# A convolution and MLP kernel on one core: x turned in 32x32 blocks by VectorE and carried through DRAM instead of transposed on TensorE

## The chip, the cores and the metric

The kernel runs on one core of one Trainium2 chip. Time is device microseconds from start to end of the program; lower is better. Besides the timed runs there is one profiled execution, from which all rows below come. The engines are TensorE (PE; its weight loads are shown as PEld), VectorE (DVE), ScalarE (ACT), GpSimd (POOL) and SyncE (SP, which here only issues DMAs). Each runs its own instructions in order and waits on semaphores for the others.

## The reference, cut to what matters

```python
# attention: 7 softmax weights per token and head, over the last 7 tokens
w = np.exp(w - max(w)); w = w / (sum(w) + 1e-9)      # weight_gen: (4, 4096, 8, 7)
x_unf = x_pad[:, idx, :].reshape(B, S, 7, 8, 24)      # x: (4, 4096, 192), 6 zero tokens ahead
attn = np.einsum('bshk,bskhg->bshg', w, x_unf)        # 16384 tokens x 192
# MLP
h = attn @ w_in                                       # (192, 2048)
g = s * np.maximum(h, 0) ** 2 + b
out = g @ w_out                                       # (2048, 192), float32
```

## The kernel before, in words

Each of the 128 partitions owns 128 consecutive tokens. The work goes in 32 steps; step i handles tokens 4i to 4i+3 of every partition, which is N = 512 tokens. All engines walk the steps in order. There is no planner: the order of the work on each engine is the order in which the code is written, and a wait stands wherever a semaphore is named.

**Float32 by parts.** TensorE multiplies in a rounded format (fp32r). So every operand is held as a high part (a rounded copy) and a low part (what the rounding lost), and each product is done in three passes: high by high, high by low, low by high. Somebody must make the two parts of everything that TensorE reads.

**The attention ("taps").** For step i+1, `taps` on VectorE multiplies 7 shifted views of `x_in` by the softmax weights (L548) and adds the products into `acc` (L563): 7 products and 6 sums of 128x768 elements. The last sum is written as two pieces, `attn_a` (the first 128 of 192 channels, L566) and `attn_b` (the last 64, L567).

**The turn.** TensorE needs channels on partitions. In the second product of step i, TensorE transposes `attn_a` (8 small transposes, L724) and `attn_b` (4, L730) into PSUM. ScalarE then writes the high parts into `xT1` and `xT2` (L360, L365, and L368 for a second copy of the 64 channels), VectorE the low parts (`lo_of_attn`, L588, L598, L602). Only then may TensorE start step i+1.

**First product.** Per step there are NG = 4 groups g, each of 4 tiles of 128 hidden units. `first_product(i, g)` is 36 matmuls (L801), two at a time on the two row halves of the array. They fill four PSUM banks, in two pairs q = 2g and q = 2g+1.

**Squares and parts of g.** For each pair q (8 in a step) ScalarE does `relu` (L382) and `square` (L386), 128x1024 each. Then the high part: for even q by ScalarE (`hi_of_g`, L393), for odd q by VectorE (a CAST, L613). Then VectorE subtracts for the low part (L620). On VectorE this is `split_g(i, q)`. Only two buffers `r` exist, so relu of pair q waits for the split of pair q-2.

**Second product.** `second_product(i, g)` is 64 matmuls (L828 and L837). Its first wait for the parts of pair 2g stands ahead of tile j = 0, and that for pair 2g+1 ahead of tile j = 2. TensorE's order in a step is first(i,0), second(i-1,3), first(i,1), second(i,0), first(i,2), second(i,1), first(i,3), second(i,2). The transposes stand inside second(i,2).

**Output.** ScalarE evacuates the sums once per step (L409), GpSimd adds two halves and the bias (L337, L342) and SyncE stores the 4 tokens with one DMA (L243). SyncE also loads the weights and x of step i+2.

**VectorE's order in a step before:** `lo_of_attn(i)`, first half of the softmax for i+1, split(i-1,6), split(i-1,7), rest of the softmax, tap 0, split(i,0), tap 1, split(i,1), taps 2 to 4, split(i,2), split(i,3), taps 5 and 6 with the last sum, split(i,4), split(i,5). Steps 0, 1 and the last are written out separately; the others are in a loop.

The functions that the change touches:

## Time and profile before

| | us |
|---|---|
| median of 3 runs | 1154.13 (1153.81 to 1157.73) |
| the profiled execution's own time | 1154.27 |
| its span in the trace | 1152.0 |
| TensorE busy | 1137.4 |
| VectorE busy | 900.9 |
| ScalarE busy | 771.3 |
| GpSimd busy | 125.8 |
| DMA queues, mean | 46 GB/s |

The span is the time between the first and the last thing recorded; 2.27 us of the execution's own time lie outside it. The granted TensorE clock is shown as full (1.00) in every slice. A busy time is a sum over the whole program: it does not tell at which point in a step an engine is late. A line of the timeline gives the start, the duration, the engine and line, and what is written from what; if the engine sat idle before, the idle time and what ended it stand in brackets.

### The profile page before, as it was taken

Reading aid. Unit: us, or ns where it says so; the run is one execution under the profiler, and the core shown is the slowest. Engines: PE = TensorE matmul, PEld = TensorE weight load, DVE = VectorE, ACT = ScalarE, POOL = GpSimd, SP = SyncE. Lnnn points to the kernel's source line nnn. Section 1 sums busy time; section 2 is a strip of 40 time slices with the busy share of each in tenths; the row PEclk is TensorE's granted clock in tenths of the full one; section 3 lists DMA queues with packets and bytes.
Section 4 is the critical chain, followed back from the end, with each engine's and each line's share of the span. In section 5 each row is a group of like instructions: output and inputs, shape, how many; then the busy total and the mean of one; then the engine's idle time right before and its main releaser. Section 6 shows DMA issues by size and latency. Waiting matters only on the chain.

```text
span 1152.0 us, 32222 instructions
## 1 busy us (share of the span) xinstructions
PE 1137.4 (99%) x13288; PEld 1056.5 (92%) x13288; DVE 900.9 (78%) x1163; ACT 771.3 (67%) x844; POOL 125.8 (11%) x80
## 2 busy tenths in 40 slices
PE   6999999999999999999999999999999999999998
PEld 5899999999999999999999999999999999999997
DVE  8878877779777788777797777977778877779744
ACT  6776776667666667766676666667666766666674
POOL 2110011110111100111101111011111011110111
PEclk9999999999999999999999999999999999999999
DMA  9301111101111011110011110111101111101000
GB/s 251 60 33 40 52 52 52 31 21 52 52 52 52 14 38 52 52 52 22 29 52 52 52 52 14 38 52 52 52 18 34 52 52 52 50 15 38 14 14 29
DMA packets 20495, 52.98 MB, mean 46 GB/s; under 512 B 2338, under 2 KB 11697, under 8 KB 20477
## 3 DMA queue, kind: packets, MB, share of 16 engines
q1 hardware_dynamic: 18373, 50.57, 13.1%
q0 software_dynamic: 1984, 1.87, 1.0%
q10 hardware_dynamic: 120, 0.28, 0.1%
q8 instruction: 14, 0.23, 0.1%
q14 instruction: 4, 0.03, 0.0%
HBM read 39.83 MB, written 12.58 MB: 45 GB/s over the span
## 4 chain that ended last, share of the span: by engine, by line
PE 97%; DVE 1%; ACT 1%; DMA 0%; SPq 0%; issue 0%; DVEq 0%
PE hp L801 46%; PE op L828 35%; PE op L837 16%; PE hp L724 1%; DMA x_in<-in_x 0%; ACT r L382 0%; PE hp L730 0%; DVE g_lo L620 0%; PE op L740 0%; ACT r L386 0%; PE op L746 0%; SPq L198 0%; DVE out_sb L636 0%; ACT xT L360 0%; DVE out_sums L632 0%
## 5 line engine op out<-in xcount | busy, mean ns | idle before, releaser
L828 PE MATMUL op<-wo,g_hi 64*128 64x384 f32 x4096 | 599.2, 357 | 0.3 <-DVE g_lo L620 0.2
L837 PE MATMUL op<-wo,g_lo 64*128 64x192 f32 x4096 | 528.1, 247 | 0.0
L801 PE MATMUL hp<-xT,w_hi 64*128 64x512 f32 x3072 | 485.4, 390 | 2.3 <-DVE xT L588 0.9
L382 ACT ACTIVATE r<-hp 128x1024 f32<-128x1024 f32 x256 | 257.6, 1019 | 329.2 <-PE hp L801 329.2
L837 PEld LDWEIGHTS op<-wo,g_lo 64*128 64x128 f32 x4096 | 406.2, 188 | 4.4
L828 PEld LDWEIGHTS op<-wo,g_hi 64*128 64x128 f32 x4096 | 399.4, 184 | 5.3 <-DVE g_lo L620 0.7
L620 DVE TENSOR_TENSOR g_lo<-r,g_hi 128x1024 fp32r<-128x1024 f32 x256 | 313.1, 1224 | 33.1 <-ACT g_hi L393 25.6
L801 PEld LDWEIGHTS hp<-xT,w_hi 64*128 64x128 f32 x3072 | 289.8, 184 | 48.3 <-issue 1.3
L801 PE MATMUL hp<-xT,w_lo 64*128 64x512 f32 x1536 | 309.1, 391 | 0.0
L386 ACT ACTIVATE r<-r 128x1024 f32<-128x1024 f32 x256 | 271.0, 1059 | 6.1
L548 DVE TENSOR_TENSOR tap<-x_in,w_soft 128x768 f32<-128x768 f32 x186 | 177.5, 954 | 3.2
L801 PEld LDWEIGHTS hp<-xT,w_lo 64*128 64x128 f32 x1536 | 150.1, 184 | 25.0
L337 POOL TENSOR_TENSOR out_sums<-out_sums 128x768 f32<-128x768 f32 x31 | 57.4, 1853 | 976.5 <-DVE g_lo L620 976.5
L563 DVE TENSOR_TENSOR acc<-acc,tap 128x768 f32<-128x768 f32 x155 | 147.5, 951 | 0.0
L588 DVE TENSOR_TENSOR xT<-hp,xT 128x512 fp32r<-128x512 f32 x31 | 21.5, 692 | 158.4 <-ACT xT L360 158.4
L393 ACT ACTIVATE g_hi<-r 128x1024 fp32r<-128x1024 f32 x126 | 133.8, 1062 | 8.4
L613 DVE CAST g_hi<-r 128x1024 fp32r<-128x1024 f32 x125 | 86.4, 691 | 25.0 <-ACT r L386 23.3
L342 POOL TENSOR_TENSOR out_sb<-out_sums,bias 128x768 f32<-128x768 f32 x31 | 57.4, 1851 | 4.4
L409 ACT ACTIVATE out_sums<-op,s_col 128x1536 f32<-128x1536 f32 x31 | 47.5, 1531 | 0.0
L548 DVE TENSOR_TENSOR acc<-x_in,w_soft 128x768 f32<-128x768 f32 x31 | 29.7, 958 | 6.3 <-DVE w_soft L512 6.3
L598 DVE TENSOR_TENSOR xT<-hp,xT 64x256 fp32r<-64x256 f32 x62 | 26.1, 421 | 0.4
L360 ACT ACTIVATE xT<-hp 128x512 fp32r<-128x512 f32 x31 | 18.6, 599 | 11.0 <-PE hp L724 11.0
(53 smaller groups left out, 273.7 us busy)
## 6 DMA issues: line engine op xcount, KB each, us to landing
x_in<-in_x SPq DMA_DIRECT2D x30, 960.0 KB, 4.9
out<-out_sb SPq DMA_DIRECT2D x31, 384.0 KB, 2.3
w_in<-in_weight_gen SPq DMA_DIRECT2D x32, 112.0 KB, 2.0
wo_raw<-in_moe_w_out SPq DMA_DIRECT2D x4, 384.0 KB, 7.3
wo_sums<-in_moe_w_out POOLq DMA_DIRECT2D x4, 384.0 KB, 6.9
w_raw<-in_moe_w_in SPq DMA_DIRECT2D x4, 256.0 KB, 5.4
x_in<-in_x SPq DMA_DIRECT2D x1, 768.0 KB, 6.0
w_raw<-in_moe_w_in SPq DMA_DIRECT2D x8, 64.0 KB, 5.1
```

The costliest lines, as they stand in the source:

```text
L337: nc.gpsimd.tensor_tensor(out_sums[:, :, 0:D], out_sums[:, :, 0:D], out_sums[:, :, D:2 * D], ALU.add).then_inc(out_added, 1)
L342: nc.gpsimd.tensor_tensor(out_sb[:, :, :], out_sums[:, :, 0:D], bias[:, :].unsqueeze(1).to_broadcast([P, STEP, D]), ALU.add).then_inc(out_ ...
L382: nc.scalar.activation(r[:, b, :], hp[:, PAIR * b:PAIR * (b + 1), :], ACT.Relu).then_inc(relu_done, 1)
L386: nc.scalar.activation(r[:, q % 2, :], r[:, q % 2, :], ACT.Square).then_inc(square_done, 1)
L393: nc.scalar.activation(g_hi[:, q // 2 % 2, 0:PAIR, :], r[:, 0, :].rearrange("p (f n) -> p f n", f=PAIR), ACT.Copy).then_inc(g_hi_even_read ...
L548: nc.vector.tensor_tensor(product.rearrange("p t (h g) -> p t h g", h=H), x_in[:, parity, k:k + STEP, :].rearrange("p t (h g) -> p t h g", ...
L563: nc.vector.tensor_tensor(acc[:, :, :], acc[:, :, :], tap[:, k % 2, :, :], ALU.add).then_inc(sum_ready, 1)
L613: nc.vector.tensor_copy(g_hi[:, buf, tiles, :], pair).then_inc(g_hi_odd_ready, 1)
L620: nc.vector.tensor_tensor(g_lo[:, buf, tiles, :], pair, g_hi[:, buf, tiles, :].bitcast(F32), ALU.subtract).then_inc(g_lo_ready, 1)
L801: mm = nc.tensor.matmul(hp[:, j, :], w, xt, start=start, stop=stop)
L828: nc.tensor.matmul(op[:, t, 0:2 * D], g_hi[rows[h], g % 2, j, t * P:(t + 1) * P], wo[rows[h], k, :, :].rearrange("p a d -> p (a d)"), star ...
L837: mm = nc.tensor.matmul(op[:, t, 0:D], g_lo[rows[h], g % 2, j, t * P:(t + 1) * P], wo[rows[h], k, 0, :], start=False, stop=(k == FT - 1 an ...
```

## The change

For x of steps 3 to 31 the turn no longer runs on TensorE. `taps` now writes all six sums into `acc` (the last one whole). Then `parts_of_x` on VectorE turns `acc` in 32x32 blocks (STREAM_TRANSPOSE, 128x768), copies the result into a high part and subtracts for a low part. SyncE writes the parts into a DRAM scratch `x_bounce` with four DMAs, one for each 32 partitions (`bounce`). GpSimd waits until they have landed, does one tiny addition, and issues three DMAs that read the scratch into one of two buffers each of `xT1s` and `xT2s` (`load_xT`). TensorE waits for these at the start of the step. The columns of xT now come in another order (for each 32 partitions, 4 tokens of 32), so each output tile holds one quarter of the partitions with 4 tokens each, and a step is stored with four DMAs instead of one. The last step's stores are eight, six issued by SyncE and two by ScalarE.

ScalarE loses its part of the turn (L360 to L368), VectorE loses `lo_of_attn`. VectorE's order changes too: the softmax of a step and its tap 0 are done one step earlier, and the other taps all stand ahead of split(i,2). GpSimd's additions wait for tap 0 of a later step. The x of steps 0 to 2 is still turned by TensorE. Several buffers now share one array `scratch` (r, out_sums, out_sb, x_blocks, attn_a, first_taps).

```diff
+        turn = sb("turn", [P, 1])
+        x_parts = sb("x_parts", [P, 2, BLOCKS, STEP, Q], F32R)
+        xT1s = sb("xT1s", [P, 2, 2, N], F32R)
+        xT2s = sb("xT2s", [P, 2, 2, N], F32R)
+        x_bounce = nc.dram_tensor("x_bounce", [2 * D, N], F32, kind="Internal")
...
             def store(i):
                 sp.wait_ge(out_ready, i + 1)
-                sp.dma_start(out_rows[:, bass.ds(i * (STEP * row), STEP * row)], out_sb[:, :, :]).then_inc(out_stored, FETCH)
+                for t in range(STEP):
+                    sp.dma_start(quarter_rows[:, :, bass.ds(i * (STEP * row) + t * row, row)],
+                                 out_sb[t * Q:(t + 1) * Q, :, :]).then_inc(out_stored, FETCH)
+            def bounce(n, parity):
+                sp.wait_ge(x_parts_ready, n - BY_PE + 1)
+                for q in range(P // Q):
+                    sp.dma_start(x_bounce[:, q * P:(q + 1) * P].rearrange("(b j) c -> j b c", j=Q),
+                                 x_parts[q * Q:(q + 1) * Q, :, :, :, :].rearrange("j a f t i -> j (a f) (t i)").bitcast(F32)
+                                 ).then_inc(x_bounced, FETCH)
...
+            with sp.Fori(0, (STEPS - 8) // 2) as j:
+                loads(2 * j + 4, 0)
+                bounce(2 * j + 5, 1)
+                store(2 * j + 3)
...
# GpSimd
+            def load_xT(n, parity):
+                pool.wait_ge(x_bounced, (P // Q) * FETCH * (n - BY_PE + 1))
+                nc.gpsimd.tensor_tensor(turn[:, :], ones[:, 0:1], ones[:, 0:1], ALU.add).then_inc(xT_turn, 1)
+                by_part = x_bounce[:, :].rearrange("(a d) c -> d a c", a=2)
+                pool.dma_start(xT1s[:, parity, :, :], by_part[0:P, :, :]).then_inc(xT_loaded[parity], FETCH)
+                for h in range(2):
+                    pool.dma_start(xT2s[h * D2:(h + 1) * D2, parity, :, :], by_part[P:D, :, :]).then_inc(xT_loaded[parity], FETCH)
...
# ScalarE, in step()
-                if not last:
-                    exp_weights(i + 1)
...
+                    if q == 4 and weights:
+                        exp_weights(i + 2)
...
-                hi_of_attn_a(i + 1)
-                hi_of_attn_b(i + 1)
+                if second:
+                    hi_of_attn_a(2)
+                    hi_of_attn_b(2)
...
# VectorE
+            def parts_of_x(n, first=False):
+                dve.wait_ge(sum_ready, (K - 1) * n)
+                if not first:
+                    dve.wait_ge(x_parts_ready, n - BY_PE)
+                nc.vector.transpose(x_blocks[:, :, :, :].rearrange("p t f i -> p (t f i)"),
+                                    acc[:, :, :].rearrange("p t d -> p (t d)")).then_inc(x_blocks_ready, 1)
+                dve.wait_ge(x_blocks_ready, n - BY_PE + 1)
+                if not first:
+                    dve.wait_ge(x_bounced, (P // Q) * FETCH * (n - BY_PE))
+                by_block = x_blocks[:, :, :, :].rearrange("p t f i -> p f t i")
+                nc.vector.tensor_copy(x_parts[:, 0, :, :, :], by_block).then_inc(x_high_ready, 1)
+                dve.wait_ge(x_high_ready, n - BY_PE + 1)
+                nc.vector.tensor_tensor(x_parts[:, 1, :, :, :], by_block, x_parts[:, 0, :, :, :].bitcast(F32),
+                                        ALU.subtract).then_inc(x_parts_ready, 1)
...
+            def third_step():
+                lo_of_attn(2)
+                split_g(1, PAIRS - 2)
+                split_g(1, PAIRS - 1)
+                taps(3, 1, range(1, 4), 2 * FETCH)
+                split_g(2, 0)
+                split_g(2, 1)
+                taps(3, 1, range(4, 5), 2 * FETCH)
+                split_g(2, 2)
+                taps(3, 1, range(5, K), 2 * FETCH)
+                split_g(2, 3)
+                parts_of_x(3, first=True)
...
+            def step(i, parity, x_count, weights=True, last=False):
+                split_g(i - 1, PAIRS - 2)
+                split_g(i - 1, PAIRS - 1)
                 if not last:
+                    taps(i + 1, parity, range(1, 4), x_count)
                 split_g(i, 0)
                 split_g(i, 1)
                 if not last:
+                    taps(i + 1, parity, range(4, K), x_count)
+                    parts_of_x(i + 1)
                 split_g(i, 2)
                 split_g(i, 3)
+                if weights:
+                    shift_weights(i + 2)
                 split_g(i, 4)
+                if weights:
+                    normalise_weights(i + 2)
                 split_g(i, 5)
+                if weights:
+                    taps(i + 2, 1 - parity, range(0, 1), x_count)
...
# TensorE
+                    if n == 0 and g == 0 and not by_pe:
+                        pe.wait_ge(xT_loaded[parity], 3 * FETCH * xT_loads)
...
+            with pe.Fori(1, STEPS // 2 - 1) as j:
+                step(2 * j + 1, parity=1, xT_loads=j)
+                step(2 * j + 2, parity=0, xT_loads=j)
```

How the instructions move is best seen in the compiled order. First VectorE, in the loop, from the last taps ahead of split(i,2) to the end of split(i,3). Before, with the third and the fourth product of this piece (taps 3 and 4), each followed by a sum; REGISTER_ALU rows compute a semaphore's value or carry a wait:

```order
L563 TENSOR_TENSOR acc<-acc,tap 128x768 [waits sum_ready,tap_ready]
L547 REGISTER_ALU
L548 TENSOR_TENSOR tap<-x_in,w_soft 128x768 [waits sum_ready]
L559 REGISTER_ALU
L563 TENSOR_TENSOR acc<-acc,tap 128x768 [waits sum_ready,tap_ready]
L608 REGISTER_ALU
L619 REGISTER_ALU [waits g_used,square_done]
L620 TENSOR_TENSOR g_lo<-r,g_hi 128x1024 [waits g_hi_even_ready]
L608 REGISTER_ALU
L613 CAST g_hi<-r 128x1024 [waits g_used,square_done]
L620 TENSOR_TENSOR g_lo<-r,g_hi 128x1024 [waits g_hi_odd_ready]
```

And now, from the seventh tap's sum on (the products of taps 4, 5 and 6 stand ahead of it; `scratch` is r in the rows with g_hi, and x_blocks in those with acc and x_parts):

```order
L648 REGISTER_ALU
L650 REGISTER_ALU [waits tap_ready]
L652 TENSOR_TENSOR acc<-acc,tap 128x768 [waits sum_ready]
L660 REGISTER_ALU
L662 REGISTER_ALU [waits sum_ready]
L663 STREAM_TRANSPOSE scratch<-acc 128x768 [waits x_parts_ready]
L667 REGISTER_ALU [waits x_blocks_ready]
L669 CAST x_parts<-scratch 128x768 [waits x_bounced]
L671 TENSOR_TENSOR x_parts<-scratch,x_parts 128x768 [waits x_high_ready]
L712 REGISTER_ALU
L723 REGISTER_ALU [waits g_used,square_done]
L724 TENSOR_TENSOR g_lo<-scratch,g_hi 128x1024 [waits g_hi_even_ready]
```

What moved: between the tap sums and the split of pair 2 there now stand one more sum, the STREAM_TRANSPOSE, the CAST into x_parts and the subtraction.

Second, TensorE inside the second product of step i, group 2. Before:

```order
L832 REGISTER_ALU
L833 REGISTER_ALU [waits sum_ready]
L837 MATMUL op<-wo,g_lo 128x192 [waits relu_done]
L837 MATMUL op<-wo,g_lo 128x192
L724 MATMUL hp<-ident,attn_a 128x64 x8
L730 MATMUL hp<-ident,attn_b 128x64 x4
L828 MATMUL op<-wo,g_hi 128x384 [waits op_bank_left]
L828 MATMUL op<-wo,g_hi 128x384
L837 MATMUL op<-wo,g_lo 128x192 x2
```

The two rows with `ident` and the waits for `sum_ready` and `relu_done` ahead of them are gone in the loop of the new kernel; the L828 and L837 rows around them stay. In exchange the step's first matmul waits for the loaded x. At the start of a step before:

```order
L801 MATMUL hp<-xT,w_hi 128x512 [waits relu_done,t_lo_ready]
L801 MATMUL hp<-xT,w_hi 128x512 x3
L801 MATMUL hp<-xT,w_lo 128x512 x2
L801 MATMUL hp<-xT,w_hi 128x512 [waits t_lo_both_ready,t_hi_both_ready]
L801 MATMUL hp<-xT,w_hi 128x512 x3
L801 MATMUL hp<-xT,w_lo 128x512 x2
```

and now, where xT1s and xT2s are the buffers filled by DMA:

```order
L918 ISA
L940 MATMUL hp<-xT1s,w_hi 128x512 [waits xT_loaded_even,relu_done]
L940 MATMUL hp<-xT1s,w_hi 128x512 x3
L940 MATMUL hp<-xT1s,w_lo 128x512 x2
L940 MATMUL hp<-xT2s,w_hi 128x512 x4
L940 MATMUL hp<-xT2s,w_lo 128x512 x2
```

The waits for the high and low parts have become one wait, ahead of the first matmul and not ahead of the seventh.

Third, GpSimd's loop. Before, one step:

```order
L336 ISA [waits out_sums_ready]
L337 TENSOR_TENSOR out_sums<-out_sums 128x4x192 [waits g_lo_ready]
L340 REGISTER_ALU
L342 TENSOR_TENSOR out_sb<-out_sums,bias 128x768 [waits out_added,out_stored]
L346 REGISTER_ALU
L346 COMPARE_AND_BRANCH
```

and now one of the two steps of its loop (`scratch` is out_sums and out_sb here):

```order
L397 ISA [waits out_sums_ready]
L398 TENSOR_TENSOR scratch<-scratch 128x4x192 [waits tap_ready]
L401 REGISTER_ALU
L403 TENSOR_TENSOR scratch<-scratch,bias 128x768 [waits out_added,out_stored]
L407 REGISTER_ALU
L408 TENSOR_TENSOR turn<-ones 128x1 [waits x_bounced]
L410 DMA xT1s<-x_bounce 128x2x512
L412 DMA xT2s<-x_bounce 64x2x512 x2
```

The addition of the turn tile carries the wait for the landed scratch, and three DMAs stand behind it, ahead of the next step's additions.

## Rows read from the trace of the kernel before

**Rows 1.** The page, parts 1 and 4: busy time by engine; shares of the last chain

```profile
PE 1137.4 (99%) x13288; PEld 1056.5 (92%) x13288; DVE 900.9 (78%) x1163; ACT 771.3 (67%) x844; POOL 125.8 (11%) x80
...
PE 97%; DVE 1%; ACT 1%; DMA 0%; SPq 0%; issue 0%; DVEq 0%
```

**Rows 2.** Busy time in one step of the loop (from, to, length; each engine's busy time)

```profile
578.69:613.98 35.29, 35.29 (x416) 32.73 (x414) 27.96 (x37) 23.86 (x27) 3.70 (x2) 1.00 0.12 42
```

**Rows 3.** Timeline of TensorE (start us, length, line, operands, number of merged instructions)

```profile
576.05 0.41 PE L724 MATMUL hp<-ident,attn_a 64*128 64x64 f32 x8
...
576.40 0.42 PE L828 MATMUL op<-wo,g_hi 64*128 64x384 f32 x2
...
578.75 0.64 PE L801 MATMUL hp<-xT,w_hi 64*128 64x512 f32 x4
...
596.19 0.65 PE L801 MATMUL hp<-xT,w_hi 64*128 64x512 f32 x4
...
614.03 0.64 PE L801 MATMUL hp<-xT,w_hi 64*128 64x512 f32 x4
```

**Rows 4.** Instructions of line L724, TensorE

```profile
L724 PE MATMUL hp<-ident,attn_a x248: 213/222/225, 46.6 to 1105.5; 64*128 64x64 f32 x124
```

**Rows 5.** The waits: engine and line, what it waited for, total us, times, longest

```profile
ACT r L382 <- PE hp L801: 329.2, 126, 3.5
```

**Rows 6.** Timeline of VectorE in one step

```profile
588.56 1.23 DVE L620 TENSOR_TENSOR g_lo<-r,g_hi 128x1024 fp32r<-128x1024 f32 x1
589.71 0.95 DVE L548 TENSOR_TENSOR tap<-x_in,w_soft 128x768 f32<-128x768 f32 x1
...
595.17 1.22 DVE L620 TENSOR_TENSOR g_lo<-r,g_hi 128x1024 fp32r<-128x1024 f32 x1
596.40 0.70 DVE L613 CAST g_hi<-r 128x1024 fp32r<-128x1024 f32 x1
597.13 1.23 DVE L620 TENSOR_TENSOR g_lo<-r,g_hi 128x1024 fp32r<-128x1024 f32 x1
...
601.00 0.95 DVE L563 TENSOR_TENSOR acc<-acc,tap 128x768 f32<-128x768 f32 x1
602.08 0.69 DVE L566 TENSOR_TENSOR attn_a<-acc,tap 128x512 f32<-128x512 f32 x1
```

**Rows 7.** Timeline of ScalarE and of TensorE's weight loads in that step

```profile
582.50 1.03 ACT L382 ACTIVATE r<-hp 128x1024 f32<-128x1024 f32 x1 [1.77 <-PE hp L801]
...
586.74 1.06 ACT L386 ACTIVATE r<-r 128x1024 f32<-128x1024 f32 x1
...
600.81 0.19 PEld L828 LDWEIGHTS op<-wo,g_hi 64*128 64x128 f32 x2
```

**Rows 8.** Groups by line and shape (count, busy us, mean ns)

```profile
L563 DVE TENSOR_TENSOR acc<-acc,tap 128x768 f32<-128x768 f32 x155 | 147.5, 951 | 0.0
...
L613 DVE CAST g_hi<-r 128x1024 fp32r<-128x1024 f32 x125 | 86.4, 691 | 25.0 <-ACT r L386 23.3 <-PE op L837 1.4
...
L602 DVE CAST xT<-xT 64x512 fp32r<-64x512 f32 x31 | 13.1, 421 | 1.1
```

**Rows 9.** DMA issues by line (count, KB each, median us from issue to landing)

```profile
wo_sums<-in_moe_w_out POOLq DMA_DIRECT2D x4, 384.0 KB, 6.9
...
w_raw<-in_moe_w_in SPq DMA_DIRECT2D x8, 64.0 KB, 5.1
...
out<-out_sb SPq DMA_DIRECT2D x2, 192.0 KB, 1.9
...
wo_sums<-wo_sums POOLq DMA_DIRECT2D x1, 192.0 KB, 3.0
```

**Rows 10.** Group by line and shape: GpSimd issuing a DMA

```profile
L313 POOL DMA_DIRECT2D wo_sums<-in_moe_w_out x3 | 3.8, 1275 | 17.9 <-DMA wo_sums<-in_moe_w_out 17.9
```

**Rows 11.** Timeline of the SyncE queue, at the start and at the end

```profile
1.75 1.81 SPq L198 DMA_DIRECT2D x_in<-in_x  x4
...
1148.55 1.51 SPq L249 DMA_DIRECT2D out<-out_sb  x2
```

## What the change will do, predicted before it was run

> **What bounds the kernel now.** I read the page first: TensorE is busy 99% of the span and 97% of the chain that ended last is its matmuls [rows 1]. So a microsecond taken from TensorE's stream is a microsecond of the kernel, if nobody else becomes late. Then one step by windows: it lasts 35.29 us, TensorE is busy in all of it, VectorE in 27.96, ScalarE in 23.86 [rows 2]. VectorE has 7.3 us of room in a step, but that is a sum; where the room lies decides here. Then the waits: the large one of ScalarE is for TensorE's first product (329.2 us) [rows 5], while TensorE itself waits for nobody in the loop. Last, I laid the timelines of VectorE, ScalarE and TensorE of one step side by side [rows 3, 6, 7]. There the reader is to see two times: when the low part of pair 3 is finished, and when TensorE wants it.
>
> **What goes from TensorE.** The 12 small transposes stand between two matmul groups. From one first product to the one two groups on takes 596.19 - 578.75 = 17.44 us without them, and 614.03 - 596.19 = 17.84 with them [rows 3]: 0.40 us a step. (The matmul behind them starts 0.35 after the first of them, and the rest is a slower start.) L724 has 248 matmuls, 8 a step, so 31 steps have them [rows 4]. Steps 1 and 2 keep them, 29 lose them: 29 x 0.40 = 11.6 us less. The turn's work on ScalarE goes as well and gives nothing by itself, since ScalarE waits for TensorE anyway.
>
> **What comes onto VectorE, and where.** In the loop the split of pairs 2 and 3 now stands behind taps 4 to 6, the turn, the copy and the subtraction. Before, the low part of pair 1 starts at 588.56 and the next tap at 589.71. Six operations follow (three products, three sums), and the low part of pair 2 starts at 595.17, the cast of pair 3 at 596.40 and its low part at 597.13, done at 597.13 + 1.23 = 598.36 [rows 6]. TensorE loads the first weights of that pair (tile j = 2 of the second product of group 1) at 600.81 [rows 7]. The slack is 600.81 - 598.36 = 2.45 us.
>
> After the change the same six operations stand there (products 4, 5, 6 and sums 3, 4, 5). Independent operations overlap by 0.08 us (588.56 + 1.23 against 589.71); one that needs the result of the one ahead starts 0.03 after it (596.40 + 0.70 against 597.13) or, with waits on several values, 0.13 after it (601.00 + 0.95 against 602.08) [rows 6]. So there is added:
> - a seventh tap operation, sum 6: 0.08 + 0.03 + 0.95 = 1.06, with 0.951 of L563 [rows 8];
> - the turn: 0.13 + T;
> - the copy: 0.12 + C (its wait is of the same kind);
> - the subtraction, 128x768 like L563: 0.03 + 0.95, and 0.08 less for the overlap with the low part behind it.
>
> That is 1.06 + 0.13 + 0.12 + 0.90 = 2.21, plus T + C.
>
> C: the same operation took 691 ns for 1024 elements and 421 ns for 512 [rows 8], so 0.56 us for 768. If the strided read costs it its speed, it is 0.95, like L563 of that size. T: no row shows a block transpose. From below it is 0.56, the copy's rate; it can't be less, for it moves as many elements as that copy. From above I take two passes of a 768-element operation, 1.90. It handles 768 elements from one array to another, nearest to L563, so I take T = 0.95.
>
> The Trainium skill (Vector Engine (DVE) Microarchitecture Reference, section 3.8, The reshape front-end and per-opcode configuration) says that the transpose is pipelined to one element per cycle per lane. No run here shows that yet; by it T would be that of a plain pass, and the sum would stay as it is. By the two-pass bound the sum would be 27 us more.
>
> So the low part of pair 3 is late by 2.21 + 0.95 + 0.56 - 2.45 = 1.27 us, and TensorE stands still for that long at tile j = 2 of the step's sixth product. Is it paid once, or in every step? VectorE's start of this piece hangs on ScalarE: the cast of pair 1 follows its square (586.74 + 1.06), which follows the relu of pair 0, which sat idle 1.77 us until TensorE's first product released it at 582.50 [rows 7]. TensorE needs a fixed 600.81 - 582.50 = 18.31 us from that release to the load of pair 3's weights, and the other two engines a fixed 19.58. Both clocks start anew with every step. So it is paid in each of steps 3 to 30: 28 x 1.27 = 35.6 us. Earlier work on VectorE doesn't help, since the piece can't start before the square.
>
> Step 2 is written out in another order: only tap 4 stands ahead of split 2, and taps 5 and 6 (five operations) ahead of the cast of pair 3; there split 2 waits for ScalarE's high part, and I work out about 1.3 us late by the same durations. Its x for step 3 leaves later as well (the turn stands behind split 3), which may cost 0.4. Together 1.7.
>
> **The way through DRAM.** In the loop the parts of x are done at 595.17 + 3.72 + 0.08 = 598.97 in this step's times. Four issues by SyncE at 1.81/4 = 0.45 each make 1.8 [rows 11]; 192 KB landed in 1.9 [rows 9]; GpSimd needs 1.28 for an issue [rows 10], three make 3.8; 192 KB issued by GpSimd landed in 3.0 [rows 9]. In all 10.5, so x lies there at 609.5. TensorE wants it at 614.03 - 0.40 + 1.27 = 614.9. There are 5.4 us to spare, so I cost it at nothing. SyncE's waiting for the parts holds back the store of a step and the loads behind it; these have a whole step. GpSimd's additions start behind tap 0, when VectorE has nothing to do until the end of a step, and ScalarE wants their buffer only after the second pair of the next step.
>
> The Trainium skill warns (SBUF — State Buffer, section SBUF: two separate sides) that a VectorE copy in its fast mode keeps GpSimd from writing its DMA's descriptors. The casts are 0.7 us long, and at most one or two fall into the issuing. By that rule the path would be 1.4 us longer and still be hidden. No row here shows it.
>
> **The end.** The last stores: the first pair's parts were ready when SyncE issued at 1148.55, the second issue ended 1.51 later [rows 11]. Now SyncE issues six instead of two. At 0.45 each it ends the last 2.7 after 1148.55, 1.2 us later than before. The prologue I take as equal.
>
> **The sum.** 1152.0 - 11.6 + 35.6 + 1.7 + 1.2 = 1178.9 us of span. Outside it lay 2.27 us, so 1181.2 for the execution; the profiled one (1154.27) is as good as the median (1154.13). I predict 1181.
>
> **The rivals.**
> - *The piece is covered, and the change is faster.* If VectorE's piece is no longer than TensorE's 18.31 us, nothing stops TensorE: 1152.0 - 11.6 + 1.7 + 1.2 + 2.3 = 1145.6. The place is the wait of the second product of group 1. It decides at T + C = 0.24 for no stall; the whole breaks even at a stall of 0.31, which is T + C = 0.55. For it speaks the 7.3 us of room in the step; against it that C alone is 0.56 by the rows, and that the room can't be used: the piece begins when ScalarE's square lets it. An overlap of dependent operations that I can't see would be needed. 0.10. A stall of about 0.3, and so no difference: 0.05.
> - *The block transpose runs at the copy's rate* (T = 0.56): stall 0.88, 28 x 0.88 = 24.6, time 1170. 0.08.
> - *Transpose or copy are slower.* C = 0.95: stall 1.66, 46.5, time 1192. T = 1.90: stall 2.22, 62.2, time 1208. For it speaks that one reads blocks with a stride and the other is new here. 0.15.
> - *x comes too late from DRAM.* With the landings of other rows, 5.1 for small packets and 6.9 for GpSimd's [rows 9], the path is 1.8 + 5.1 + 3.8 + 6.9 = 17.6 against 15.9 to spare: 1.7 late in 29 steps, 49 more, 1230. Against it: those rows are from the start, where many transfers lay in the queues. The point is a path of 15.9 us. 0.05.
>
> **How the numbers follow.** My forecast, a stall near 1.3 us in 28 steps, has 0.57. A measurement of this kernel can tell about 0.5% (6 us) from no change. Slower holds the forecast and three rivals: 0.57 + 0.08 + 0.15 + 0.05 = 0.85. Faster 0.10, same 0.05. The range for 8 in 10 leaves out the faster and the same case and the late x, and reaches from the fast transpose with a little less stall (1164) to the slow copy or half of the slow transpose (1200).
>
> **What the profile after would show.** TensorE's second-product rows with idle time released by VectorE's low part (the g_lo subtraction), about 1.2 us and once a step; VectorE without a wait for ScalarE's high part of x; the transpose near 950 ns and the copy near 560; the step 36.2 us long; no L724 or L730 rows behind step 2; the x loads landed some 5 us ahead of the step. I am wrong if a step is at or under 35.3 us, if TensorE's idle time is released by a DMA, or if the stall stands at pair 5 or pair 7.

## The result, and the profile after

The changed kernel takes 1186.13 us (median of 4 runs, 1185.87 to 1189.58) against 1154.41 us for the kernel before on the same chip. The ratio is 1.0276, with a 95% interval of 1.0248 to 1.0303: 2.8% slower. The profiled execution took 1186.05 us with a span of 1184.3; before it was 1154.27 with 1152.0.

First the page, parts 1 and 4, as in [rows 1]:

```profile
PE 1142.3 (96%) x12940; PEld 1033.2 (87%) x12940; DVE 921.2 (78%) x1105; ACT 717.2 (61%) x728; POOL 197.6 (17%) x196
...
PE 48%; DVE 25%; issue 13%; ACT 10%; DVEq 1%; DMA 1%; POOL 1%; ACTq 0%; SPq 0%; POOLq 0%
```

TensorE was 97% of the last chain; now it is 48%, and VectorE 25%. TensorE has 348 matmuls fewer than before (29 steps of 12), and yet it is busy 5 us longer. Then one step by windows, as in [rows 2] (length; busy time of TensorE, its weight loads, VectorE, ScalarE and GpSimd, with the number of instructions; granted clock; DMA share and GB/s):

```profile
596.09:632.28 36.19, 35.40 (x404) 31.88 (x402) 28.50 (x35) 21.97 (x22) 6.15 (x6) 1.00 0.39 91
```

It lasts 36.19 us against 35.29, and TensorE's busy time (35.40) is now less than the step. The waits say for whom it stops (total us, times, longest); the first row is the counterpart of [rows 5]:

```profile
ACT scratch L461 <- PE hp L940: 316.4, 99, 6.5
...
ACT scratch L461 <- DVE g_lo L724: 102.0, 27, 3.8
...
PEld op L967 <- DVE g_lo L724: 32.4, 33, 1.1
PE op L967 <- DVE g_lo L724: 24.4, 30, 0.9
PEld hp L940 <- DMA xT2s<-x_bounce: 2.6, 1, 2.6
PE hp L940 <- DMA xT2s<-x_bounce: 2.4, 1, 2.4
```

TensorE's second product waits for VectorE's low part some 30 times, for up to 1.1 us, and only once for x from DRAM. VectorE's timeline of the step, in the place of [rows 6]:

```profile
605.97 1.23 DVE L724 TENSOR_TENSOR g_lo<-scratch,g_hi 128x1024 fp32r<-128x1024 f32 x1
607.11 0.95 DVE L637 TENSOR_TENSOR tap<-x_in,w_soft 128x768 f32<-128x768 f32 x1
...
611.70 1.94 DVE L652 TENSOR_TENSOR acc<-acc,tap 128x768 f32<-128x768 f32 x2
613.68 0.98 DVE L663 STREAM_TRANSPOSE scratch<-acc 128x768 f32<-128x768 f32 x1
614.78 0.56 DVE L669 CAST x_parts<-scratch 128x768 fp32r<-128x768 f32 x1
615.38 0.96 DVE L671 TENSOR_TENSOR x_parts<-scratch,x_parts 128x768 fp32r<-128x768 f32 x1
616.25 1.22 DVE L724 TENSOR_TENSOR g_lo<-scratch,g_hi 128x1024 fp32r<-128x1024 f32 x1
617.39 0.69 DVE L717 CAST g_hi<-scratch 128x1024 fp32r<-128x1024 f32 x1
618.11 1.23 DVE L724 TENSOR_TENSOR g_lo<-scratch,g_hi 128x1024 fp32r<-128x1024 f32 x1
```

From 605.97 to 619.34 it has no gap above 0.14 us; at 619.34 the low part of pair 3 is done. TensorE and its weight loads at that time, and ScalarE, in the place of [rows 3, 7]:

```profile
618.35 0.25 PE L976 MATMUL op<-wo,g_lo 64*128 64x192 f32 x2
619.39 0.44 PE L967 MATMUL op<-wo,g_hi 64*128 64x384 f32 x2 [0.79 <-DVE g_lo L724]
```

```profile
619.39 0.19 PEld L967 LDWEIGHTS op<-wo,g_hi 64*128 64x128 f32 x2 [1.02 <-DVE g_lo L724]
```

```profile
617.56 1.03 ACT L461 ACTIVATE scratch<-hp 128x1024 f32<-128x1024 f32 x1 [3.73 <-DVE g_lo L724]
```

Pair 3 is tile j = 2: two tiles of the second product run, then TensorE stands still and goes on 0.05 us after VectorE's subtraction ends. (ScalarE's relu of pair 4 waits too, since the buffer of pair 2 comes free later. TensorE doesn't wait for that one.)

By groups, for [rows 8 and 10]: the new operations and GpSimd's issues.

```profile
L663 DVE STREAM_TRANSPOSE scratch<-acc 128x768 f32<-128x768 f32 x29 | 28.4, 978 | 2.2
L671 DVE TENSOR_TENSOR x_parts<-scratch,x_parts 128x768 fp32r<-128x768 f32 x29 | 27.8, 958 | 1.0
L410 POOL DMA_DIRECT2D xT1s<-x_bounce x29 | 21.6, 745 | 0.0
L669 DVE CAST x_parts<-scratch 128x768 fp32r<-128x768 f32 x29 | 16.2, 560 | 3.3
```

**Where the 32.3 us of span came from.** I took the time from one evacuation of the sums (ScalarE, once a step) to the next. Before, a step is 35.285 us. After, the steps alternate between 36.27 and 36.18 (the two halves of the unrolled loop). From the third evacuation to the last the kernel before needs 987.96 us and this one 1013.99: 26.0 more. The first two intervals are 35.24 and 39.22 against 34.08 and 35.29: 5.1 more. Behind the last evacuation it is 1.1 more. With 0.1 ahead of the first, this is all of it.

### The profile page after: what moved, and what is told of

The parts are those of the page before. It is cut to its first block, busy times and chain, and to the rows that moved or that the text cites. A ratio compares the mean times of both kernels' runs of the same rounds, so it can differ in the third digit from the quotient of the medians.

```text
span 1184.3 us, 31443 instructions
## 1 busy us (share of the span) xinstructions
PE 1142.3 (96%) x12940; PEld 1033.2 (87%) x12940; DVE 921.2 (78%) x1105; ACT 717.2 (61%) x728; POOL 197.6 (17%) x196
## 4 chain that ended last, share of the span: by engine, by line
PE 48%; DVE 25%; issue 13%; ACT 10%; DVEq 1%; DMA 1%; POOL 1%; ACTq 0%; SPq 0%; POOLq 0%
PE hp L940 22%; PE op L967 18%; DVE acc L652 9%; PE op L976 8%; DVE g_lo L724 6%; ACT scratch L465 5%; ACT scratch L461 5%; DVE g_hi L717 3%; DVE tap L637 2%; DVE scratch L663 2%; DVE x_parts L669 1%; DMA xT2s<-x_bounce 0%; DMA x_in<-in_x 0%; PE op L876 0%; POOL scratch L403 0%
## 5 line engine op out<-in xcount | busy, mean ns | idle before, releaser
L967 PE MATMUL op<-wo,g_hi 64*128 64x384 f32 x4096 | 599.7, 358 | 24.8 <-DVE g_lo L724 24.4
L461 ACT ACTIVATE scratch<-hp 128x1024 f32<-128x1024 f32 x256 | 257.5, 1019 | 418.4 <-PE hp L940 316.4
L724 DVE TENSOR_TENSOR g_lo<-scratch,g_hi 128x1024 fp32r<-128x1024 f32 x256 | 315.3, 1232 | 204.8 <-ACT g_hi L472 199.5
L940 PE MATMUL hp<-xT1s,w_hi 64*128 64x512 f32 x2048 | 325.8, 394 | 4.1 <-DMA xT2s<-x_bounce 2.4
L465 ACT ACTIVATE scratch<-scratch 128x1024 f32<-128x1024 f32 x256 | 270.9, 1059 | 6.1
L940 PEld LDWEIGHTS hp<-xT1s,w_hi 64*128 64x128 f32 x2048 | 184.4, 184 | 39.9 <-DMA xT2s<-x_bounce 2.6
L940 PE MATMUL hp<-xT1s,w_lo 64*128 64x512 f32 x1024 | 205.1, 394 | 0.0
L652 DVE TENSOR_TENSOR acc<-acc,tap 128x768 f32<-128x768 f32 x184 | 175.1, 952 | 1.2
L940 PE MATMUL hp<-xT2s,w_hi 64*128 64x512 f32 x1024 | 161.0, 390 | 0.4 <-DVE xT2s L706 0.4
L472 ACT ACTIVATE g_hi<-scratch 128x1024 fp32r<-128x1024 f32 x126 | 133.6, 1060 | 10.7
L940 PEld LDWEIGHTS hp<-xT1s,w_lo 64*128 64x128 f32 x1024 | 97.3, 184 | 21.2
L940 PE MATMUL hp<-xT2s,w_lo 64*128 64x512 f32 x512 | 102.9, 396 | 0.0
```

The costliest lines, as they stand in the source:

```text
L461: nc.scalar.activation(r[:, b, :], hp[:, PAIR * b:PAIR * (b + 1), :], ACT.Relu).then_inc(relu_done, 1)
L465: nc.scalar.activation(r[:, q % 2, :], r[:, q % 2, :], ACT.Square).then_inc(square_done, 1)
L472: nc.scalar.activation(g_hi[:, q // 2 % 2, 0:PAIR, :], r[:, 0, :].rearrange("p (f n) -> p f n", f=PAIR), ACT.Copy).then_inc(g_hi_even_read ...
L652: nc.vector.tensor_tensor(acc[:, :, :], acc[:, :, :], tap[:, k % 2, :, :], ALU.add).then_inc(sum_ready, 1)
L724: nc.vector.tensor_tensor(g_lo[:, buf, tiles, :], pair, g_hi[:, buf, tiles, :].bitcast(F32), ALU.subtract).then_inc(g_lo_ready, 1)
L940: mm = nc.tensor.matmul(hp[:, j, :], w, xt, start=start, stop=stop)
```

## The experiments

Each ratio is to runs of the kernel before on the same chip, with its 95% interval.

**1. One tap more ahead of split 0.** Tap 4 (a product and a sum) goes from behind split 1 to ahead of split 0, nothing else. The two theories are the wait at pair 3 and a cost that comes with the new path wherever the piece stands.

```diff
-                    taps(i + 1, parity, range(1, 4), x_count)
+                    taps(i + 1, parity, range(1, 5), x_count)
...
-                    taps(i + 1, parity, range(4, K), x_count)
+                    taps(i + 1, parity, range(5, K), x_count)
```

> The changed kernel with tap 4 (its product and the sum of tap 3) moved from ahead of the split of pair 2 to ahead of the split of pair 0, in the loop's steps 3 to 30. Theory (the piece of VectorE between the splits of pairs 1 and 3 stops TensorE): the piece gets 1.86 us shorter and starts at most 0.6 later, because VectorE has 0.55 and 0.78 us idle ahead of the splits of pairs 0 and 1; the stall of 1.04 us goes, 28 steps x 1.04 = 29 us: 1157. Rival (the way through DRAM and its traffic cost the time, not VectorE's order): 1186, unchanged. If both have a part, between.

Measured: 1157.07 us, ratio 1.0024 [1.0014, 1.0034], span 1154.1. One step, and TensorE's waits:

```profile
599.25:634.40 35.15, 35.15 (x406) 31.86 (x402) 28.04 (x35) 21.98 (x23) 5.78 (x6) 1.00 0.41 95
```

```profile
PEld op L967 <- DVE g_lo L724: 2.9, 5, 1.1
...
PE op L967 <- DVE g_lo L724: 1.5, 2, 0.8
```

The step has TensorE busy in all of its 35.15 us, and the waits for the low part are down from 33 to 5. All of the loop's stall was the length of VectorE's piece between the split of pair 1 and that of pair 2. VectorE's work is the same; it only stands where VectorE had been idle. 0.13 us of the 0.40 that the transposes took are won, not all; experiments 4 to 6 and 10, 11 are on that.

**2. The parts of x behind split 3.** `parts_of_x` moves from ahead of split 2 to behind split 3. This takes the piece from the low part and puts it on the way through DRAM.

```diff
-                    parts_of_x(i + 1)
                 split_g(i, 2)
                 split_g(i, 3)
+                if not last:
+                    parts_of_x(i + 1)
```

> The changed kernel with the turn, copy and subtraction behind the split of pair 3 instead of ahead of the split of pair 2 (steps 3 to 30). Theory: the stall at pair 3 goes (1.04 us a step), but x leaves VectorE 3.15 us later; in the changed kernel it landed about 3.5 us ahead of its step, so it is now 0.6 to 0.9 us late in each step, and TensorE waits for the DMA instead: about 1181. If the way through DRAM had the 5.4 us to spare that I predicted: 1157. Rival (VectorE's order is not what costs): 1186.

Measured: 1181.89 us, 1.0229 [1.0203, 1.0255]. TensorE's waits:

```profile
PE hp L941 <- DMA xT2s<-x_bounce: 18.4, 29, 2.4
...
PEld hp L941 <- issue: 13.0, 17, 1.4
PEld hp L941 <- DMA xT2s<-x_bounce: 12.9, 14, 2.6
...
PEld op L968 <- DVE g_lo L724: 2.9, 5, 1.1
```

The wait changed its releaser: now it is the DMA, in 29 steps, and in the loop the low part is no longer late. Most steps take 35.6 to 36.6; two at the start take 40.7 and 38.7, and in these the granted clock fell as well (see the last section). So x has some 3.5 us to spare in the changed kernel, not more: three operations later and it is the bound.

**3. A larger turn tile.** TensorE's first products take 4.22 us in the changed kernel and 4.15 before (below). A larger `turn` moves xT1s; I wanted to see whether its place matters. GpSimd's addition still writes one element of it, here and in the experiments below.

```diff
-        turn = sb("turn", [P, 1])
+        turn = sb("turn", [P, 2])
```

> The changed kernel with the one-element tile turn made two elements, which moves xT1s, xT2s and all behind them from an offset of 4 modulo 8 bytes to 0 modulo 8, as before the change. Theory A (the first product is slower, 4.22 against 4.15 us, because of the address of xT): 4.15 again. Since TensorE then comes to pair 3 sooner, half of it turns into stall: 0.14 us a step x 28 + 0.28 in 4 steps = 5 us less, 1181. Theory B (slower because of the DMA traffic or another order): first product 4.22, time 1186.

Measured: 1186.77 us, 1.0279 [1.0260, 1.0297], first product 4.22. It tells nothing of places if it moved nothing. That is so if each tile takes a multiple of 32 bytes, which fits this experiment and the next, but no trace shows an address. All places below are my count of the tiles under this assumption.

**4. The kernel before, with xT moved by 32 bytes.** A tile of 4 bytes that nobody uses stands ahead of xT1, and nothing else differs.

```diff
+        shift = sb("shift", [P, 1])
         xT1 = sb("xT1", [P, 2, N], F32R)
```

> The kernel before with one float32 allocated ahead of xT1, so that xT1, xT2 and all behind them lie 4 bytes further. Nothing else. Theory A (address): each first product takes 4.22 instead of 4.15 us, 4 in a step, 32 steps: 9 us more, 1163. Theory B (the change's traffic or order): 1154, unchanged.

Measured: 1162.67 us, 1.0070 [1.0052, 1.0088], as forecast. One first product (36 matmuls) by windows, of the kernel before and then of this one:

```profile
587.47:591.62 4.15, 4.15 (x40) 3.52 (x38) 4.08 (x6) 2.24 (x3) 0.00 (x0) 1.00 0.00 0
```

```profile
600.60:604.82 4.22, 4.22 (x40) 3.88 (x38) 4.07 (x6) 0.66 (x2) 0.00 (x0) 1.00 0.00 0
```

The clock is full in both, no DMA moves anything, and TensorE is busy in all of both. The same 36 matmuls take 0.07 us longer, four times a step: 31 steps x 0.27 = 8.4 of the 8.6 us. So the places of the tiles alone can cost 0.07 us a first product, with no turn by VectorE and no DRAM scratch. The slower first product of the changed kernel doesn't come from x's new way either: at 58.23 us, in step 1, whose x TensorE still turns and before anything goes through DRAM, it already takes 4.22. That it comes from the places, which the change moved, is the likely cause and not shown, since no place tried in the changed kernel brought 4.15 back (experiments 5, 6 and 10).

**5 and 6. xT one 32-byte piece further, in the changed kernel and in experiment 1.** Theory A was that the start must be a multiple of 64 bytes. `turn` gets 16 elements.

```diff
-        turn = sb("turn", [P, 1])
+        turn = sb("turn", [P, 16])
```

> The changed kernel with the tile turn made 16 elements (64 bytes) wide, nothing else. The two-element tile of e3 left the first product at 4.22 us, while four more bytes ahead of xT1 in the kernel before (e4) made it 4.22 instead of 4.15. Both fit an allocation in pieces of 32 bytes: then the change moved xT by an odd number of them, e3 moved nothing, and e4 moved by one. Theory A (xT at an even number of 32-byte pieces is read faster): first product 4.15; in the changed kernel half of the gain becomes stall at pair 3, so about 5 us less than 1186: 1181. Theory B (the address is not it): 4.22 and 1186.

> e1 (tap 4 early) with the 64-byte tile turn. Theory A: without a stall at pair 3 all of the faster first product shows: 4 x 0.07 us x 31 steps = 8.7 us under e1's 1157: 1148, 0.5% under the kernel before (1154). A step is 34.88 us. Theory B: 1157.

Measured: 1186.28 us, 1.0273 [1.0258, 1.0289], and 1155.94 us, 1.0016 [1.0007, 1.0025]; first products of 4.20 to 4.21. Theory A's times (1181 and 1148) both missed, and A fell. The times are near theory B's (1186 and 1157), but B's 4.22 isn't right either: the first product is 0.01 to 0.02 shorter.

**7. The block transpose twice.** It doubles one suspected term of VectorE's piece.

```diff
-                nc.vector.transpose(x_blocks[:, :, :, :].rearrange("p t f i -> p (t f i)"),
-                                    acc[:, :, :].rearrange("p t d -> p (t d)")).then_inc(x_blocks_ready, 1)
+                turned = x_blocks[:, :, :, :].rearrange("p t f i -> p (t f i)")
+                nc.vector.transpose(turned, acc[:, :, :].rearrange("p t d -> p (t d)")).then_inc(first_turn, 1)
+                dve.wait_ge(first_turn, n - BY_PE + 1)
+                nc.vector.transpose(turned, acc[:, :, :].rearrange("p t d -> p (t d)")).then_inc(x_blocks_ready, 1)
```

> The changed kernel with the STREAM_TRANSPOSE done twice (the second waits for the first and writes the same). Theory (VectorE's piece sets the step): each further 1.02 us on the piece (0.98 and a gap of 0.04) is a further 1.02 us of stall, 28 steps, and 1 in step 2: 1186 + 29 = 1215, the stall at pair 3 being 2.06. Rival (VectorE has room, something else stops TensorE): 1186.

Measured: 1224.35 us, 1.0613 [1.0597, 1.0630], 9 us above the forecast. Most steps are 37.19 or 37.29, 1.02 more than in the changed kernel: 0.978 of the transpose and a gap of 0.04, as forecast. Four steps of the loop are longer, at 38.8 to 38.9. The first row is one of these, the second the step behind it; the other two are inside the long one:

```profile
434.06:472.93 38.87, 37.23 (x402) 33.63 (x400) 29.48 (x35) 21.97 (x23) 6.11 (x6) 0.96 0.37 86
472.93:510.13 37.20, 35.68 (x402) 32.04 (x400) 29.48 (x35) 21.99 (x23) 6.12 (x6) 1.00 0.37 89
```

```profile
448.06:450.06 2.00, 1.05 (x14) 0.81 (x12) 1.93 (x4) 1.86 (x3) 0.00 (x0) 0.89 0.99 189
450.06:452.06 2.00, 2.00 (x18) 2.00 (x18) 1.18 (x2) 2.00 (x3) 0.05 (x1) 0.50 0.65 137
```

After the longer stall the granted clock falls to 0.50, the 1.2 GHz level, for a few microseconds. Each time costs 1.58 us, 6.3 in all. Step 2 is 2.3 us longer than in the changed kernel, and it has such a fall too. In the profiled execution (1222.95 us) the 37 us are so about 28.6 for the doubled transpose in the loop, 6.3 for the clock in the loop and 2.3 for step 2. In the loop the transpose's worth of wait is exact; the forecast had no term for the clock.

**8. The kernel before, with all taps ahead of split 2.** The same mechanism with none of the new parts: taps 5 and 6 move ahead of split 2.

```diff
-                    taps(i + 1, parity, range(2, 5), x_count)
+                    taps(i + 1, parity, range(2, K), x_count)
                 split_g(i, 2)
                 split_g(i, 3)
-                if not last:
-                    taps(i + 1, parity, range(5, K), x_count)
```

> The kernel before, with its transposes on TensorE and no DRAM scratch, but taps 5 and 6 and the last sums moved ahead of the split of pair 2. They take 603.19 - 598.27 = 4.92 us in the trace of before; the slack is 2.45. Theory: the low part of pair 3 is 2.47 us late in each of 30 steps: 74 us more, 1228, and none of it has to do with DRAM or the block transpose. Rival (the stall needs the new path): 1154.

Measured: 1230.89 us, 1.0662 [1.0646, 1.0679]. The step is 37.65, 2.37 more than before, and three are 39.22 to 39.29. TensorE's wait for the low part, and one of the long steps:

```profile
PE op L826 <- DVE g_lo L620: 56.7, 61, 1.6
```

```profile
514.27:553.49 39.22, 37.35 (x414) 33.88 (x412) 27.96 (x37) 23.84 (x27) 3.71 (x2) 0.96 0.11 38
```

Here too the granted clock is 0.96 over the long step. VectorE's order alone, with the same work on every engine, costs 77 us, a few of them by the clock that fell behind its stalls.

**9. Experiment 1, and step 2 in the loop's order.** In step 2 the taps and the parts of x are put where the loop has them, and GpSimd's first additions wait for a tap and no longer for a low part.

```diff
-                    pool.wait_ge(g_lo_ready, 2 * PAIRS - 1)
+                    pool.wait_ge(tap_ready, K * 3 + 1)
...
-                taps(3, 1, range(1, 4), 2 * FETCH)
+                taps(3, 1, range(1, 5), 2 * FETCH)
                 split_g(2, 0)
                 split_g(2, 1)
-                taps(3, 1, range(4, 5), 2 * FETCH)
-                split_g(2, 2)
                 taps(3, 1, range(5, K), 2 * FETCH)
-                split_g(2, 3)
                 parts_of_x(3, first=True)
+                split_g(2, 2)
+                split_g(2, 3)
```

> e1 (tap 4 early in steps 3 to 30) with two more moves: step 2 gets the order of the loop (its taps 1 to 4 ahead of the split of pair 0, taps 5 and 6 and the turn ahead of the split of pair 2), and GpSimd's first additions wait for the first tap of step 3, not for the low part of pair 6 of step 1, so that they run while VectorE waits and not beside it. In e1 steps 1 and 2 (from one evacuation of the sums to the next but one) take 5 us more than in the kernel before: 0.9, 0.3 and 1.1 us of TensorE's time in step 2 is stall by VectorE, 2.5 us the wait for the DMA of x at step 3. Theory (these are VectorE slowed by GpSimd and x turned late): 4 us go, 1153. Rival (they are the price of filling the new way): 1157.

Measured: 1153.29 us, 0.9992 [0.9983, 1.0001]. The first two intervals are 35.61 and 36.10 instead of 35.22 and 39.13 in experiment 1, and TensorE no longer waits for x from DRAM. Two waits stay in step 2: 1.2 us at its start, for VectorE's copy of x, and 1.0 at pair 3. The two intervals give 2.6 us; the medians differ by 3.8. Of experiment 1's ten executions four took 1155.7 to 1155.9 us (the profiled one is among them) and six 1156.9 to 1159.0. A fall of the clock in step 2 in these six, as the last section shows it in other kernels with this wait, would explain the rest; it isn't shown. Since two things moved at once, their shares aren't known either.

**10. Experiment 9 with xT at another place, and 11. the kernel before with xT moved by 64 bytes.** Theory C was about the start within 128 bytes, D that nothing is to be won. `turn` gets 32 elements in one (the diff is to experiment 9); a `shift` of 16 elements stands ahead of xT1 in the other.

```diff
-        turn = sb("turn", [P, 1])
+        turn = sb("turn", [P, 32])
```

```diff
+        shift = sb("shift", [P, 16])
         xT1 = sb("xT1", [P, 2, N], F32R)
```

> e12 with the tile turn made 128 bytes wide, so that xT1s begins at 64 modulo 128 bytes, as xT1 did in the kernel before (148160); in the changed kernel it begins at 32 modulo 64 (130784), in e9 and e5 at 0 modulo 128 (130816), where the first product took 4.20 to 4.21 us. Theory C (64 modulo 128 is what gives 4.15): 9 us under e12, 1144, which is 0.8% under the kernel before. Theory D (it is not the place within 128 bytes): 4.20 to 4.22, 1152.

> The kernel before with 64 bytes allocated ahead of xT1: xT1 begins at 148224, 0 modulo 128, where it was 64 modulo 128; in e4 it was 32 modulo 64. Theory C: first product 4.20 to 4.21, 7 us more, 1161. Theory D (only an odd number of 32-byte pieces is slow, and in the changed kernel something else is too): 4.15, 1154.

Measured: 1150.53 us, 0.9971 [0.9959, 0.9982], with steps of 35.04; and 1161.86 us, 1.0069 [1.0053, 1.0084], with first products of 4.20 to 4.21. In the first of them the first product stayed at 4.23 and the second went from 4.57 to 4.53, which no theory had. Neither C nor D gives both numbers. The first of the two is the fastest of all here, 0.3% under the kernel before.

## Why the prediction was right, and where its sizes were off

1181 was predicted and 1186 measured; the mechanism, the place and the sign were right. That the number is so near is in part luck. In the span 26.9 us more were predicted and 32.3 measured, and this 5.4 is, but for small terms, what is left of three errors: the stall 5.5 too large, the slower first products of 7.8 that had no term, and step 2, 3.8 too small.

**The place and the repeat.** Right. The stall stands at j = 2 of the sixth product, is released by the low part of pair 3, and comes in each step of the loop. Experiment 1 takes it away with one tap moved and nothing else, experiment 8 makes it in the kernel before, and experiment 7 lengthens it by what the doubled operation takes.

**The new operations.** T was taken as 0.95 and is 0.978, C as 0.56 and is 0.560, the subtraction 0.95 and 0.958; the gaps are 0.04 or 0.14 ahead of the transpose (in the two halves of the loop) and 0.12 behind it. The Trainium skill's statement that the block transpose keeps one element per cycle per lane (Vector Engine (DVE) Microarchitecture Reference, section 3.8, The reshape front-end and per-opcode configuration) fits: 978 ns stand beside 952 for a plain sum of as many elements (L652). The rivals with a faster or a slower T or C fell.

**The size of the stall.** The term "28 x 1.27" was too large: it is 1.03 and 1.12 in turn. From ScalarE's relu of pair 0 (at 599.90) the low part of pair 3 was done after 19.44 us, and in the other half of the loop after 19.54; I had 19.58. TensorE wanted it after 18.47, and I had 18.31. These 0.16 are two and a half first products at 0.07 more each. (Worked out, and not tested by itself.) The rest is the gap ahead of the transpose, 0.04 in one half of the loop instead of 0.13.

**What I had at nothing.** A step after is 35.285 - 0.40 + 4 x 0.07 + 1.07 = 36.23, which is the measured mean. The slower first products (4 x 0.07) had no term. They are 28 x 0.28 = 7.8 us in the loop, and outweigh the smaller stall: 26.0 us measured for the loop, 24.4 predicted. So two thirds of what the missing transposes give (11.6 us) went to a side effect that the diff doesn't show, most likely the new places of the tiles (experiment 4).

**Step 2.** This term was the worst. "Together 1.7", less the 0.4 that step 2 saves too, made 1.3; measured are 5.1. By TensorE's groups three stalls of 0.9, 0.34 and 1.06 stand where I had one of 1.3, and x of step 3 is 2.57 late where I had 0.4. Of these only the last, 1.06, stands at pair 3, where my 1.3 was. The first is at the step's start, on the splits of the step before, where I had looked at nothing. (In three other kernels with the same step 2, experiments 3, 5 and 6, the profiled execution took 1.2 to 1.6 us more for it: see the last section.) VectorE, and GpSimd beside it:

```profile
85.93 1.23 DVE L724 TENSOR_TENSOR g_lo<-scratch,g_hi 128x1024 fp32r<-128x1024 f32 x1 [0.53 <-ACT g_hi L472]
87.07 0.69 DVE L717 CAST g_hi<-scratch 128x1024 fp32r<-128x1024 f32 x1
87.79 2.76 DVE L724 TENSOR_TENSOR g_lo<-scratch,g_hi 128x1024 fp32r<-128x1024 f32 x1
90.48 3.47 DVE L637 TENSOR_TENSOR tap<-x_in,w_soft 128x768 f32<-128x768 f32 x2
```

```profile
87.33 2.13 POOL L398 TENSOR_TENSOR scratch<-scratch 128x768 f32<-128x768 f32 x1 [43.16 <-DVE g_lo L724]
89.54 2.72 POOL L403 TENSOR_TENSOR scratch<-scratch,bias 128x768 f32<-128x768 f32 x1
```

GpSimd's additions were released by a low part in step 2, and not behind a tap as in the loop, so they ran beside VectorE's busiest stretch. The subtraction of 1.23 took 2.76, and two products of 1.82 took 3.47: 3.2 us went to VectorE's delay. I had written that GpSimd's additions start when VectorE has nothing to do; that holds for the loop only. Experiment 9 moves them and changes the order of step 2, and 2.6 us of these two intervals go.

**The way through DRAM.** Mis-sized, but hidden as said. SyncE's issues, GpSimd's, and the next step's first product:

```profile
616.36 2.64 SPq L280 DMA_DIRECT2D x_bounce<-x_parts  x4
```

```profile
621.91 0.25 POOL L408 TENSOR_TENSOR turn<-ones 128x1 f32<-128x1 f32 x1 [27.79 <-DMA x_bounce<-x_parts]
622.11 0.74 POOL L410 DMA_DIRECT2D xT1s<-x_bounce  x1
622.85 1.52 POOL L412 DMA_DIRECT2D xT2s<-x_bounce  x2
```

```profile
x_bounce<-x_parts SPq DMA_DIRECT2D x116, 192.0 KB, 3.5
xT1s<-x_bounce POOLq DMA_DIRECT2D x29, 512.0 KB, 4.5
xT2s<-x_bounce POOLq DMA_DIRECT2D x58, 256.0 KB, 5.1
```

The parts are done at 616.34. The last issue starts at about 623.6 and lands 5.1 later by the median, at 628.7 (a landing counts from the start of its issue). That is 12.4 us instead of 10.5: SyncE's issues took 2.64 against 1.8 and the landings 3.5 and 5.1 against 1.9 and 3.0, while GpSimd's issues were cheaper, 2.3 against 3.8. The step's first product is at 632.28, so about 3.5 us are left of my 5.4; over the steps from 4 on the trace has 2.9 to 3.8. Experiment 2 uses them up. The rows I had used [rows 9] are of other patterns; here SyncE's pieces are 512 bytes long (128 values of one channel) and GpSimd moves 512 KB in one issue. The rival in which x comes too late was thus nearer than its 0.05.

**The end.** 1.1 us later, 1.2 predicted. SyncE issues six stores, in the place of [rows 11]:

```profile
1179.93 2.68 SPq L285 DMA_DIRECT2D out<-scratch  x6
```

The issues take 2.68 us instead of 1.51, the 1.2 of the forecast. Two smaller things nearly cancel: from the last evacuation to the first issue it is 0.2 more (three first products at 0.07 more are as much), and from the last issue to the end 0.3 less.

**The faster rival** failed for the reason given, but only by one tap's place. I had written that the room in the step can't be used. That held for this order: 1.87 us of VectorE's work could move ahead of split 0, where it was idle for 0.55 and 0.78 us (ahead of splits 0 and 1), and experiment 1 comes within 0.3% of the kernel before.

## What to carry to other kernels

Work that is moved to an engine with room must be laid into its timeline between the two waits that bound it; the engine's busy share doesn't say whether it fits, and a piece of 1.9 us in the right or the wrong half of a step was worth 29 us here. Where a stall repeats each step, look for idle time of that engine ahead of the piece before giving up the change. And when a change adds or resizes tiles, time the kernel before with only the places shifted: that alone was 0.7%, where the removed transposes give 1.0%.

## What the runs showed of the hardware that I had not expected

- **The place of tiles in SBUF changed the time of matmuls.** In the kernel before 36 first-product matmuls took 4.15 us, 4.22 with a small tile ahead of xT1 (experiment 4) and 4.20 to 4.21 with 64 bytes ahead of it (experiment 11). By my count xT1 starts at byte 148160 of each partition, at 148192 and at 148224; only the differences matter here. In the changed kernel it was 4.22 at 130784, 4.20 to 4.21 at 130816 and 4.23 at 130880, with the second product at 4.53 in the last and at 4.56 to 4.58 elsewhere. All tiles behind xT1 move with it, xT2 and those of g too, so which operand matters isn't settled, and I found no rule in these six places; it stays open.
- **Some instructions of VectorE and GpSimd didn't overlap.** In the rows of step 2 GpSimd's addition ends at 89.46; with its usual 1.23 behind that the subtraction would end at 90.69, and it ended at 90.55. GpSimd's second addition, with its usual 1.85 behind 90.55, would end at 92.40, and ended at 92.26. In experiment 9 they met a copy instead of these (L706, 1.77 us where it is 0.42 alone). In each case the later one ran as if it had begun when the other ended, to within 0.15 us. The Trainium skill states such a lock (SBUF — State Buffer, section SBUF: two separate sides): of a VectorE instruction with two SBUF inputs, or in a two-port mode, and a GpSimd instruction, whichever starts first holds a shared pair of ports for the whole instruction. These rows agree. It doesn't settle what my prediction weighed, GpSimd's issues beside VectorE's casts: an issue took 745 and 761 ns on average, and no run here took the casts away.
- **The granted clock fell behind short stalls, and not always behind the same one.** Over a step with such a fall the mean is 0.96; it is 0.50, the 1.2 GHz level, for a few microseconds, beginning about when TensorE goes on after a wait. In the loop of the changed kernel, with 1.03 to 1.12 us of stall a step, there was none. With about 2.1 (experiment 7) four of 28 steps lost 1.58 us each, and with 2.37 (experiment 8) three lost 1.6 and a fourth fall stands ahead of the first evacuation. It also fell once in step 2, where TensorE waits for x, in the traces of experiments 2, 3, 5, 6 and 7 (waits of 2.2 to 3.1 us), and not in those of the changed kernel and of experiment 1, where it waits 2.4 and 2.3 us. The interval of step 2 in the changed kernel, and in experiment 3:

```profile
94.91:134.13 39.22, 35.89 (x402) 31.88 (x402) 33.13 (x37) 22.11 (x22) 6.62 (x6) 1.00 0.44 115
```

```profile
94.61:135.39 40.78, 37.46 (x402) 33.12 (x402) 33.12 (x37) 22.09 (x22) 6.62 (x6) 0.96 0.42 110
```

  The same work took 1.56 us more. So the length of the stall alone doesn't decide it; what does isn't shown.
